# Attention in groups of two steps, scores from 64 rows, and all high parts of q and k made on the chip

## The chip, the core and the metric

The kernel runs on one core of one Trainium2 chip. The time is device microseconds of one launch, from the first instruction to the last. Five engines work side by side, each in the order of its own program: TensorE (PE: matmuls and transposes, with the weight load as a row of its own, PEld), VectorE (DVE), ScalarE (ACT), GpSimd (POOL) and SyncE (SP, which here issues loads). They wait for each other through semaphores. SP, ACT and POOL issue DMAs.

## The reference

Three layers in a chain, all in float32. Windowed attention with a linear bias by distance, over 4 batches, 8 heads, 576 rows and 64 columns a head:

```python
scores = scale * np.matmul(q, k.transpose(0, 1, 3, 2))
mask = (rel >= 0) & (rel < window)          # window = 128
scores = np.where(mask, scores + bias[None], -1000000000.0)
scores = scores - np.max(scores, axis=-1, keepdims=True)
attn = np.exp(scores)
attn = attn / (np.sum(attn, axis=-1, keepdims=True) + 1e-09)
return np.matmul(attn, v)
```

Its 2304 x 512 output goes through a top-1 mixture of 8 experts (each row picks the expert with the largest logit, 512 to 1024 to 512 with a relu, times the gate), and then through a dense mixture of 4 experts of the same size, summed with given shares of each row.

## The kernel before, in words

**Stages.** Attention comes first (up to some 164 us), with the routing of the top-1 layer worked out between its steps. Then come the top-1 experts, tile by tile of 128 rows, while the weights of the eight experts stream in through two slots, and from some 430 us on the dense layer in 24 units. The first expert's low parts and all of the second slot lie in memory that attention uses. The change edits the attention stage and the few lines behind it.

**Steps of attention.** A pair is two heads of a batch (16 pairs, `NP`). A pair has five steps (`QT`) of 128 query rows, the last of 64 (`ROWS`); a step is the same query rows of both heads, 80 steps in all (`DUOS`, index `j`). A step's keys are its own 128 and the 128 ahead of them, so its scores are 128 x 256 for each head, 128 x 128 in a pair's first step and 64 x 192 in the last.

Products of float32 are made from two parts: a value is rounded to the type fp32r, of which a matmul is one instruction (the high part), and the rest is the low part, one subtraction. q and k come turned, with 64 partitions for the 64 columns of a head, and doubled (`twice`): the same 64 rows stand on partitions 0 to 63 and on 64 to 127. The low part of q is put over its upper copy, so that one matmul over 128 rows adds q_low x k_high and q_high x k_high (L1602) and a second one the same with k's low part (L1603). The high parts of the pairs from the third on are fetched by a DMA of their own that rounds on its way (`load_qk_hi`, L570, on GpSimd's queue); from the twelfth pair on (`ACT_CASTS`) those of k are made by ScalarE (L914) instead. GpSimd subtracts (L587 for k, L593 for q). VectorE and ScalarE do the first pair at the start (L1124 to L1129, L864), ScalarE the high parts of the second.

A step goes through the engines in this order:

- TensorE: `scores` (four matmuls, two for each head, in bank j mod 2, both heads in one bank);
- VectorE: `mask_scores` (L1166), twice: scale, bias, mask and row minimum of the negated scores out of the bank;
- ScalarE: `soften` (L883), twice: exponential with the sums of the rows;
- TensorE: `turn_probs` (L1614): two or four transposes; ScalarE: `copy_turned` (L892) out of the bank;
- TensorE: `pv` (L1630): probabilities by v, the two heads on output partitions 0 to 63 and 64 to 127, each matmul in two passes;
- VectorE: `copy_heads` (L1178); TensorE: `back` (L1646): turns the heads back, with the gate's columns beside the identity, into banks 6 and 7; VectorE: `norm` (L1201, L1204) divides by the sums, a pair's first three steps and its last two.

**What sets the order.** Everything is written out by hand. TensorE's loop (L1667 to L1680) runs, for each j, the scores of step j, the turns of j - 2, pv of j - 4, back of j - 5. VectorE's and ScalarE's loops have the same counter, and VectorE's runs the steps of the routing at given distances behind a batch (`ROUTE`, `CHOICE`, `AHEAD`). GpSimd splits pair p once the scores of pair p - 2 are done (`scores_ready`, L579); between pairs it scatters the finished rows of a batch (`SCATTER_AFTER`, L636) and starts the loads of the first expert's weights (`HI_AFTER`). SP loads raw q and k of pair n + 1 once pair n - 1 is split (L480), and v of pair n once pv of pair n - 2 is done (L487); the two waits stand one behind the other on its queue.

Of the kernel before, what the change touches and what calls it, by code (L numbers as in the profile page):

```python
# [18 lines left out]
P = 128  # L19
F32 = mybir.dt.float32  # L20
# [49 lines left out]
OT_BUFFERS = 4  # L70
# [8 lines left out]
SOFT_DUOS = 4  # L79
BANKS = 2  # L80


def build(nc, qk, v_in, w_gate, weights, probs, out):
# [3 lines left out]
    with ExitStack() as ctx:  # L87
# [38 lines left out]
        qk_sb = place("qk_raw", [P, 2, 2, 2, S], F32, att)  # L126
        qkh = place("qk_split", [P, 3, 2, 2, S], F32R, att)
        kl = place("k_lo", [P, 2, 2, S], F32R, att)
# [5 lines left out]
        pt_sb = place("probs_t", [P, SOFT_DUOS, 4 * P], F32, att)  # L134
# [4 lines left out]
        ot_sb = place("heads_t", [P, OT_BUFFERS, P], F32, att)  # L139
# [112 lines left out]
        qk_hi = [sem(f"qk_hi{i}") for i in range(3)]  # L252
# [4 lines left out]
        k_split = sem("k_split")  # L257
        k_cast = sem("k_cast")
# [81 lines left out]
        PV_LAG = 4  # L340
        BACK_LAG = PV_LAG + 1
        LAGS = BACK_LAG + 1
# [5 lines left out]
        TURN_EARLY = DUOS + 3  # L348
        WARM_FIRST = 5
        WARM_SECOND = 5  # L350
        PIECES = [(1, 0), (1, 1), (0, 0), (0, 1)]
        SPLIT_AT = [PIECES[0:2], PIECES[2:4]]
# [3 lines left out]
        SHARE_AT = 18  # L356
        ACT_CASTS = 11
        ALIBI_AT = 8
        EXPS_AT = 4
# [6 lines left out]
        def raw_loads_of(n):  # L366
            return 16 if n < 2 else 16 + n // 2 * 32
# [65 lines left out]
        def batch_due(j, after):  # L433

            at = j - (QT * PAIRS + BACK_LAG) - after
            b = at // (QT * PAIRS)
            return [b] if at % (QT * PAIRS) == 0 and 0 <= b < B else []

        def pair_due(j, duo):

            n = (j - duo) // QT
            return [n] if (j - duo) % QT == 0 and 0 <= n < NP else []
# [3 lines left out]
        def _(sp):  # L446
            def load_qk(p, k):
                if p < 2:
                    sp.dma_start(qk_sb[:, k].rearrange("p a h s -> p (a h s)"),
                                 qk[:, bass.ds(p * (4 * S), 4 * S)]).then_inc(qk_in[k], 16)  # L450
                else:
                    sp.dma_start(qk_sb[:, k, 1].rearrange("p h s -> p (h s)"),
                                 qk[:, bass.ds(p * (4 * S) + 2 * S, 2 * S)]).then_inc(qk_in[k], 16)
                    sp.dma_start(qk_sb[0:DH, k, 0].rearrange("p h s -> p (h s)"),
                                 qk[0:DH, bass.ds(p * (4 * S), 2 * S)]).then_inc(qk_in[k], 16)
# [95 lines left out]
        def _(pool):  # L551
# [15 lines left out]
            def load_qk_hi(p):  # L567

                parts = 1 if p >= ACT_CASTS else 2
                pool.dma_start(qkh[:, hi_buffer(p), 0:parts].rearrange("p a h s -> p (a h s)"),  # L570
                               qk[:, bass.ds(p * (4 * S), parts * 2 * S)]).then_inc(qk_hi[hi_buffer(p)], 16)

            def split_qk(p, k):

                at = hi_buffer(p)
                if p == 1:
                    pool.wait_ge(second_hi, 2)
                else:
                    pool.wait_ge(scores_ready, (p - 1) * QT)  # L579
                if p + 1 < NP:  # L580
                    load_qk_hi(p + 1)
                if p > 1:
                    pool.wait_ge(qk_in[k], raw_loads_of(p))
                    pool.wait_ge(qk_hi[at], (p + 1) // 3 * 16)
                if p >= ACT_CASTS:
                    pool.wait_ge(k_cast, 2 * (p - ACT_CASTS + 1))
                g.tensor_tensor(kl[:, k], qk_sb[:, k, 1], qkh[:, at, 1].bitcast(F32),  # L587
                                ALU.subtract).then_inc(k_split, 1)

                pool.wait_ge(k_split, p)  # L590
                if p == 1:
                    pool.wait_ge(second_hi, 4)
# [1331 lines left out]
```

## Time and profile before

| | |
|---|---|
| runs | 1193.01, 1198.76, 1197.41 us, median 1197.41 |
| profiled execution | 1194.13 us, its span 1192.5 us |
| TensorE busy | 1165.0 us (98% of the span) |
| VectorE, ScalarE, GpSimd busy | 703.8, 436.6, 799.4 us |
| DMA | 181.75 MB, mean 152 GB/s |
| granted clock of TensorE | 0.998 |

The span reaches from the first to the last instruction of the profile. A busy share is a mean over stages with different limits. Matmuls overlap each other, and the length of one includes its way through the array, so a timeline is read by the distance from start to start, not by the length of one. The chain of waits follows the work that ended last back to what released each piece of it.

### The profile page before, as it was taken

To read this page: it belongs to the slowest core of one execution; us is meant where nothing else is said; L and a number is where in the kernel's file an instruction comes from. 1 tells how busy PE (TensorE), PEld (TensorE's weight loads), DVE (VectorE), ACT (ScalarE), POOL (GpSimd) and SP (SyncE) were. 2 spreads that over 40 slices of the span, in tenths; PEclk is the share of its full clock that TensorE was granted. 3 is DMA by queue.
4 is the path that set the end of the run, shared out by engine and by line. 5 is a ranking of instruction groups with operands and counts; after the bars stand their busy time and mean duration, and the time that the engine had idled before them with its cause. 6 is when DMAs were issued, how large, how long until landed. Compare 5 with 4: busy or idle time off the path is not lost.

```text
span 1192.5 us, 19315 instructions
## 1 busy us (share of the span) xinstructions
PE 1165.0 (98%) x6456; PEld 1019.9 (86%) x6457; DVE 703.8 (59%) x1589; ACT 436.6 (37%) x920; POOL 799.4 (67%) x541
## 2 busy tenths in 40 slices
PE   7999899999999999999999999999999999999996
PEld 6877777888878889999999999999999999999995
DVE  6777875222222266666666666666666666666664
ACT  6777741111211243333333333333333333333330
POOL 7568775666666766568668776587678676666662
PEclk9999999999999999999999999999999999999999
DMA  9998978788888521222212232122111221111111
GB/s 294 336 316 246 334 271 305 291 321 318 315 316 319 192 72 71 81 80 80 80 71 72 80 115 82 51 90 80 71 71 71 89 107 71 71 58 56 65 36 53
DMA packets 47853, 181.75 MB, mean 152 GB/s; under 512 B 10016, under 2 KB 16160, under 8 KB 32032
## 3 DMA queue, kind: packets, MB, share of 16 engines
q1 hardware_dynamic: 28880, 111.95, 26.9%
q0 software_dynamic: 9536, 56.64, 13.4%
q10 hardware_dynamic: 9360, 12.17, 2.9%
q8 instruction: 45, 0.74, 0.3%
q14 instruction: 32, 0.26, 0.1%
HBM read 161.45 MB, written 19.36 MB: 152 GB/s over the span
## 4 chain that ended last, share of the span: by engine, by line
PE 79%; DMA 7%; issue 5%; POOL 4%; DVE 2%; ACT 1%; POOLq 1%; SPq 0%; DVEq 0%; ACTq 0%
PE ps L1860 33%; PE ps L1803 29%; DMA w_raw<-weights 3%; PE ps L1717 3%; PE ps L1701 3%; PE ps L1630 3%; POOL w_split L647 3%; DMA w_split<-weights 3%; PE ps L1646 2%; PE ps L1614 2%; PE ps L1602 1%; DMA qk_raw<-q_k_turned 1%; PE ps L1603 1%; POOL k_lo L587 0%; PE ps L1756 0%
## 5 line engine op out<-in xcount | busy, mean ns | idle before, releaser
L1556 DVE SCALAR_TENSOR_TENSOR out_sums<-ps,share_token,out_sums 128x512 f32<-128x512 f32 x270 | 202.4, 750 | 130.7 <-PE ps L1860 129.4
L1803 PE MATMUL ps<-x_hi,w_hi 128*128 128x384 f32 x672 | 225.4, 335 | 1.2 <-DVE h_lo L1540 1.2
L1803 PE MATMUL ps<-x_lo,w_hi 128*128 128x384 f32 x672 | 225.4, 335 | 0.0
L1860 PE MATMUL ps<-w_hi,h_hi 128*128 128x512 f32 x576 | 225.4, 391 | 0.0
L1860 PE MATMUL ps<-w_hi,h_lo 128*128 128x512 f32 x576 | 225.1, 391 | 0.0
L1803 PE MATMUL ps<-x_hi,w_lo 128*128 128x384 f32 x672 | 225.1, 335 | 0.0
L1860 PE MATMUL ps<-w_lo,h_hi 128*128 128x512 f32 x576 | 225.0, 391 | 0.0
L765 POOL TENSOR_TENSOR w_lo<-w_raw,w_hi 128x1024 fp32r<-128x1024 f32 x48 | 115.2, 2400 | 157.1 <-ACT w_hi L1030 157.0
L647 POOL TENSOR_TENSOR w_split<-w_raw,w_split 128x2048 fp32r<-128x2048 f32 x30 | 137.9, 4601 | 65.0 <-DMA w_split<-weights 41.0
L1057 ACT ACTIVATE h_hi<-ps 128x384 fp32r<-128x384 f32 x192 | 90.3, 492 | 207.1 <-DVE ps L1525 152.9
L760 POOL TENSOR_TENSOR w_lo<-w_raw,w_hi 128x1024 fp32r<-128x1024 f32 x48 | 116.0, 2416 | 55.2 <-ACT w_hi L1041 55.2
L741 POOL TENSOR_TENSOR w_raw<-w_raw 128x256 f32<-128x256 f32 x188 | 138.7, 738 | 14.7
L1030 ACT CAST w_hi<-w_raw 128x1024 fp32r<-128x1024 f32 x47 | 49.5, 1053 | 261.2 <-PE ps L1860 261.2
L1803 PEld LDWEIGHTS ps<-x_hi,w_hi 128*128 128x128 f32 x672 | 126.3, 188 | 3.3 <-issue 1.5
L1803 PEld LDWEIGHTS ps<-x_hi,w_lo 128*128 128x128 f32 x672 | 126.2, 188 | 1.8
L1860 PEld LDWEIGHTS ps<-w_hi,h_lo 128*128 128x128 f32 x576 | 108.1, 188 | 22.7
L1860 PEld LDWEIGHTS ps<-w_lo,h_hi 128*128 128x128 f32 x576 | 108.2, 188 | 21.4
L1860 PEld LDWEIGHTS ps<-w_hi,h_hi 128*128 128x128 f32 x576 | 108.3, 188 | 21.2
L1803 PEld LDWEIGHTS ps<-x_lo,w_hi 128*128 128x128 f32 x672 | 126.2, 188 | 0.0
L1540 DVE SCALAR_TENSOR_TENSOR h_lo<-ps,h_hi 128x384 fp32r<-128x384 f32 x192 | 106.2, 553 | 12.8 <-ACT h_hi L1057 7.7
L1701 PE MATMUL ps<-w_split,x_t_hi 128*128 (+1 forms) x336 | 105.8, 396 | 4.6 <-DVE x_t_lo L1211 2.2
L1717 PE MATMUL ps<-w_split,h_t_hi 128*128 (+1 forms) x320 | 100.8, 396 | 0.7 <-DVE y L1232 0.7
(233 smaller groups left out, 1862.0 us busy)
## 6 DMA issues: line engine op xcount, KB each, us to landing
w_raw<-weights SPq DMA_DIRECT2D x80, 1024.0 KB, 4.8
w_split<-weights POOLq DMA_DIRECT2D x32, 1024.0 KB, 8.5
qk_split<-q_k_turned POOLq DMA_DIRECT2D x9, 1152.0 KB, 10.2
qk_raw<-q_k_turned SPq DMA_DIRECT2D x14, 576.0 KB, 6.4
v<-v_tiles SPq DMA_DIRECT2D x16, 320.0 KB, 5.6
y_sorted<-y ACTq DMA_DIRECT2D x20, 256.0 KB, 4.4
x_rows<-x_by_expert ACTq DMA_DIRECT2D x19, 256.0 KB, 5.1
x_by_expert<-zeros SPq DMA_DIRECT2D x16, 260.0 KB, 9.4
```

The source lines that it names most:

```text
L647: g.tensor_tensor(Wl[slot][:, c, :], raw[:, i % 2, :], Wh[slot][:, c, :].bitcast(F32), ALU.subtract).then_inc(split_done, 1)
L741: g.tensor_tensor(to, x, y, op).then_inc(w_sums, 1)
L760: g.tensor_tensor(Ul[u % 2][:, 3:7].rearrange("p o x -> p (o x)"), raw[:, sums_at(u), 0:4 * KC * P], Uh[u % 2][:, 3:7].rearrange("p o x -> ...
L765: g.tensor_tensor(W2l[u % 2][:].rearrange("p f x -> p (f x)"), raw[:, u % 2, 4 * KC * P:UNIT], W2h[u % 2][:].rearrange("p f x -> p (f x)") ...
L1030: a.copy(W2h[u % 2][:].rearrange("p f x -> p (f x)"), raw[:, u % 2, 4 * KC * P:UNIT]).then_inc(w2_hi, 1)
L1057: a.activation(Hh[u % 2][:, f, half * HALF_T:(half + 1) * HALF_T], ps[:, bank, 0:HALF_T], ACT.Relu).then_inc(h2_hi, 1)
L1540: v.scalar_tensor_tensor(out=Hl[u % 2][:, f, cols], in0=ps[:, bank, 0:HALF_T], scalar=0.0, in1=Hh[u % 2][:, f, cols].bitcast(F32), op0=ALU ...
L1556: v.scalar_tensor_tensor(out=a_, in0=ps[:, 4 + t % 3, :], scalar=share_, in1=a_, op0=ALU.mult, op1=ALU.add).then_inc(acc_done, 1)
L1701: last = mm(ps[:, half, :], x[:, c, :], part(w, half, c * HALF), start=(k == 0), stop=(k == 3 * DC - 1))
L1717: last = mm(ps[:, y_bank(i), :], h[:, f, :], part(w, 2 + half, f % n * D), start=(f == 0 and k == 0), stop=(f == 2 * n - 1 and k == 2))
L1803: last = mm(ps[:, bank, 0:HALF_T], wt[:, w, c * P:(c + 1) * P], xt[:, c, x, :], start=(k == 0), stop=(k == 3 * KC - 1))
L1860: last = mm(ps[:, 4 + t % 3, :], ht[:, f, t * P:(t + 1) * P], wt[:, f, :], start=(k == 0), stop=(k == n - 1))
```

## The change

Attention is run in groups of two steps (`GROUPS`, index `i`): for each i TensorE runs the scores of group i, the turns of i - 2 (`TURN_LAG`), pv of i - 3 (`PV_LAG`), back of i - 4 (`BACK_LAG`), two steps of each. VectorE masks the group's first heads and then its second heads, and copies the heads of two steps in one instruction. ScalarE softens the first heads, copies the turned probabilities of the group two back, and softens the second heads.

q and k are no longer doubled: partitions 0 to 63 hold the first head of a pair and 64 to 127 the second. A step's scores are three products for each head (high x high, high x low, low x high), each over 64 rows, alternating between the heads. Each head of a group has a bank of its own, from three banks in turn (0, 1, 4); pv has one bank (5), and so have the ranks. Raw q and k of a pair are one load of 576 KB. No high part is fetched; GpSimd makes those of every pair from the third on, in halves of 288 columns, each followed by its subtraction.

The routing steps move to groups (`ROUTE`, `CHOICE`, `AHEAD`). The warm-up matmuls ahead of the second head's first scores now stand ahead of the scores of groups 1 and 2. The diff, cut to its core:

```diff
-        PV_LAG = 4
+        TURN_LAG = 2
+        PV_LAG = 3
         BACK_LAG = PV_LAG + 1
...
             def load_qk(p, k):
-                if p < 2:
-                    sp.dma_start(qk_sb[:, k].rearrange("p a h s -> p (a h s)"),
-                                 qk[:, bass.ds(p * (4 * S), 4 * S)]).then_inc(qk_in[k], 16)
-                else:
...
+                sp.dma_start(qk_sb[:, k].rearrange("p a s -> p (a s)"),
+                             qk[:, bass.ds(p * (2 * S), 2 * S)]).then_inc(qk_in[k], 16)
...
             def split_qk(p, k):
...
                 else:
+                    pool.wait_ge(qk_in[k], (p // 2 + 1) * 16)
                     pool.wait_ge(scores_ready, (p - 1) * QT)
-                if p + 1 < NP:
-                    load_qk_hi(p + 1)
...
+                for a_ in range(2):
+                    for first in range(0, S, S // 2):
+                        cols = slice(first, first + S // 2)
+                        if p > 1:
+                            g.tensor_copy(qkh[:, at, a_, cols], qk_sb[:, k, a_, cols]).then_inc(hi_cast, 1)
+                            pool.wait_ge(hi_cast, 4 * (p - 2) + 2 * a_ + first // (S // 2) + 1)
+                        done = g.tensor_tensor(qkl[:, k, a_, cols], qk_sb[:, k, a_, cols], qkh[:, at, a_, cols].bitcast(F32),
+                                               ALU.subtract)
+                done.then_inc(qk_lo, 1)
...
-            for j in range(DUOS + LAGS):
...
+            for i in range(GROUPS + BACK_LAG):
...
+                if i < GROUPS:
+                    for j in steps_of(i):
+                        soften(j, 0)
+                if i == 0:
+                    cast(1, 0, slice(0, S), second_hi)
+                if 0 <= i - TURN_LAG < GROUPS:
+                    for j in steps_of(i - TURN_LAG):
+                        copy_turned(j)
+                if i < GROUPS:
+                    for j in steps_of(i):
+                        soften(j, 1)
...
-            def copy_heads(j):
...
+            def copy_heads(i):
+
+                w = group_at(2 * i + 1) + ROWS[(2 * i + 1) % QT]
+                if i >= 2:
+                    dve.wait_ge(back_done, 2 * (i - 1))
+                dve.wait_ge(pv_done, 2 * i + 2)
+                v.tensor_copy(ot_sb[:, i % 2, 0:w], ps[:, PV_BANK, 0:w]).then_inc(heads_copied, 1)
...
-            CHOICE = {13: (most_rows, choose, exchange), 14: (name_places, name_first), 18: (exchange_counts, exchange_rows)}
-            AHEAD = {9: (miss,), 10: (jumps,), 11: (reaches,)}
-            ROUTE = {3: (shift, pick, mark), 5: (gate_sum, gate_share), 7: (count,), 8: (add_ranks, put)}
+            CHOICE = {5: (most_rows, choose, exchange), 6: (name_places, name_first), 8: (exchange_counts, exchange_rows)}
+            AHEAD = {5: (miss, jumps), 6: (reaches,)}
+            ROUTE = {0: (shift,), 1: (pick, mark), 2: (gate_sum, gate_share), 3: (count, add_ranks), 4: (put,)}
...
+            def scores(i):
+
+                pe.wait_ge(scores_masked, 4 * i - 2 + 2 * BANKS)
+                for j in steps_of(i):
...
+                    qh, kh, ql, kl = qkh[:, at, 0], qkh[:, at, 1], qkl[:, k, 0], qkl[:, k, 1]
+                    for x, (q_, k_) in enumerate(((qh, kh), (qh, kl), (ql, kh))):
+                        for hd in range(2):
+                            last = mm(ps[0:m, score_bank(i, hd), col:col + w], q_[hd * DH:(hd + 1) * DH, t * P:t * P + m],
+                                      k_[hd * DH:(hd + 1) * DH, first:first + w], start=(x == 0), stop=(x == 2))
+                    last.then_inc(scores_ready, 1)
...
+            for i in range(GROUPS + BACK_LAG):
+                if i in (1, 2):
+                    for k in range(WARM_SECOND):
+                        mm(ps[:, PV_BANK, 0:2 * P], ident[:], mask[:], start=True, stop=True)
+                if i < GROUPS:
+                    scores(i)
+                if 0 <= i - TURN_LAG < GROUPS:
+                    for j in steps_of(i - TURN_LAG):
+                        turn_probs(j)
+                if 0 <= i - PV_LAG < GROUPS:
...
+                    for j in steps_of(i - PV_LAG):
+                        pv(j)
...
+                if 0 <= i - BACK_LAG < GROUPS:
+                    for j in steps_of(i - BACK_LAG):
+                        back(j)
...
```

## Rows read from the trace of the kernel before

**Rows 1.** Page, part 1: busy us, share of the span, instructions.

```profile
PE 1165.0 (98%) x6456; PEld 1019.9 (86%) x6457; DVE 703.8 (59%) x1589; ACT 436.6 (37%) x920; POOL 799.4 (67%) x541
```

**Rows 2.** Windows: length, busy us by engine, granted clock, DMA share, GB/s.

```profile
40.00:60.00 20.00, 20.00 (x192) 16.05 (x188) 14.91 (x75) 15.57 (x56) 13.37 (x8) 1.00 1.08 339
...
120.00:140.00 20.00, 17.01 (x158) 13.60 (x156) 16.56 (x76) 15.39 (x53) 16.43 (x12) 1.00 0.97 327
```

**Rows 3.** Timeline of TensorE over a pair: start us, us, instructions.

```profile
34.98 0.33 PE L1602 MATMUL ps<-qk_split 128*128 128x128 f32 x1
35.15 0.28 PE L1603 MATMUL ps<-k_lo,qk_split 128*128 128x128 f32 x1
...
35.48 0.62 PE L1614 MATMUL ps<-ident,scores_probs 128*128 128x128 f32 x4
...
38.97 0.28 PE L1603 MATMUL ps<-k_lo,qk_split 128*128 128x256 f32 x1
...
39.32 0.38 PE L1614 MATMUL ps<-ident,scores_probs 128*128 128x128 f32 x2
39.63 0.66 PE L1630 MATMUL ps<-probs_t,v 128*64 128x128 f32 x8
40.21 0.51 PE L1646 MATMUL ps<-ident_gate,heads_t 128*128 128x144 f32 x2
...
42.53 0.25 PE L1603 MATMUL ps<-k_lo,qk_split 128*64 128x192 f32 x1
...
42.81 0.60 PE L1614 MATMUL ps<-ident,scores_probs 128*128 128x128 f32 x4
...
43.94 0.33 PE L1602 MATMUL ps<-qk_split 128*128 128x128 f32 x1
```

**Rows 4.** Waits of the weight load, 20 to 100 us: total us, times, longest.

```profile
PEld ps L1646 <- issue: 4.5, 26, 0.2
PEld ps L1630 <- ACT probs_t L892: 3.7, 22, 0.2
PEld ps L1630 <- issue: 2.4, 14, 0.2
```

**Rows 5.** GpSimd's groups by line and shape: busy us, mean ns, idle before.

```profile
L741 POOL TENSOR_TENSOR w_raw<-w_raw 128x256 f32<-128x256 f32 x188 | 138.7, 738 | 14.7
...
L760 POOL TENSOR_TENSOR w_lo<-w_raw,w_hi 128x1024 fp32r<-128x1024 f32 x48 | 116.0, 2416 | 55.2 <-ACT w_hi L1041 55.2
...
L587 POOL TENSOR_TENSOR k_lo<-qk_raw,qk_split 128x1152 fp32r<-128x1152 f32 x15 | 39.8, 2653 | 17.3 <-DMA qk_raw<-q_k_turned 8.5 <-ACT qk_split L914 4.4 <-DMA qk_split<-q_k_turned 4.3
L593 POOL TENSOR_TENSOR qk_split<-qk_raw,qk_split 64x1152 fp32r<-64x1152 f32 x15 | 39.6, 2640 | 1.2
L636 POOL DMA_INDIRECT x_by_expert<-x,token_place x20 | 23.3, 1164 | 10.7 <-DVE token_place L1304 4.7 <-issue 4.3 <-POOL x L624 1.1
...
L775 POOL CAST w_hi<-w_raw 128x1024 fp32r<-128x1024 f32 x1 | 1.0, 1036 | 0.1
L770 POOL CAST w_hi<-w_raw 128x768 fp32r<-128x768 f32 x1 | 0.8, 829 | 3.1 <-PE ps L1717 3.1
```

**Rows 6.** Chain of waits, 0 to 30 us: start us, us, what.

```profile
0.95 5.29 DMA qk_raw<-q_k_turned
...
8.33 0.30 PE ps L1602
...
17.07 0.26 PE ps L1602
```

**Rows 7.** Chain of waits from the last scores on.

```profile
157.22 0.09 PE ps L1603
...
163.81 0.39 PE ps L1646 x2
...
191.18 4.61 POOL w_split L647
...
348.03 4.60 POOL w_split L647
```

More of the change, by code:

```diff
@@ L251, in build @@
         back_done = sem("back_done")
-        qk_hi = [sem(f"qk_hi{i}") for i in range(3)]
+        hi_cast = sem("hi_cast")
         first_k = sem("first_k")
@@ L431, in y_bank, with batch_due, pairs_due @@
             return 6 if second_early(i) else 5
[L433 to L442, printed above, removed]
+        def batch_due(i, after):
+            at = i - (QT * PAIRS // 2 - 1 + BACK_LAG) - after
+            b = at // (QT * PAIRS // 2)
+            return [b] if at % (QT * PAIRS // 2) == 0 and 0 <= b < B else []
+        def pairs_due(i, t, lag):
+            return [n for n in range(NP) if (n * QT + t) // 2 + lag == i]
         @block.sync
@@ L859, in _, with cast, soften @@
             act.sem_inc(aux_moved, 16 * (EARLY + 1))
[L861 removed]
+            def cast(n, a_, cols, done):
                 act.wait_ge(qk_in[n % 2], 16)
[L864 to L871 removed]
+                a.copy(qkh[:, hi_buffer(n), a_, cols], qk_sb[:, n % 2, a_, cols]).then_inc(done, 1)
+            for first, end in FIRST_COLS:
+                cast(0, 0, slice(first, end), first_q)
+            cast(1, 1, slice(0, S), second_hi)
+            def soften(j, hd):
                 n, t = divmod(j, QT)
                 w, m = window(t)[1], ROWS[t]
[L875 removed]
+                if j == 0 and hd == 0:
                     act.wait_ge(den_set, 1)
[L877 removed]
+                if t == 0 and hd == 0 and n >= 2:
                     act.wait_ge(den_summed, n - 1)
[L879 to L886 removed]
+                slot = (2 * j + hd) % (2 * SOFT_DUOS)
+                act.wait_ge(scores_masked, mask_count(j, hd))
+                ins = a.activation(sp_sb[0:m, slot, 0:w], sp_sb[0:m, slot, 0:w], ACT.Exp,
+                                   bias=low[0:m, slot:slot + 1], scale=-1.0,
+                                   accum_out=den[0:m, n % 2, t, hd, 0:1])
+                if hd == 1:
+                    ins.then_inc(probs_ready, 1)
             def copy_turned(j):
@@ L1375, in _ @@
                     alibi(H - 1)
-                for b in batch_due(j, 0):
+                for b in batch_due(i, 0):
                     sum_logits(b)
                 for after, steps in ROUTE.items():
-                    for b in batch_due(j, after):
-                        for step in steps:
-                            step(b)
+                    for b in batch_due(i, after):
+                        if b < B - 1:
+                            for step in steps:
+                                step(b)
```

239 lines of the change are left out of this document (84 added, 155 removed).

## The prediction

> **What bounds the kernel now.** I read the page first: TensorE is busy for 1165.0 of a span of 1192.5 us [rows 1], but that is a mean over stages, so the next view is the table of windows over the attention stage, the only one that the diff edits. From 40 to 60 us TensorE counts as busy for the whole 20.00 us at granted clock 1.00, VectorE for 14.91, ScalarE for 15.57, GpSimd for 13.37, and the DMA share is 1.08: the DMA engines are full beside a full TensorE. From 120 to 140 us TensorE drops to 17.01 [rows 2]. So two things can bound attention: TensorE's own order of work in the undisturbed stretch, and late q and k in the disturbed one.
>
> The timeline of TensorE over one pair of heads gives the size of both. The first score matmul of a pair starts at 34.98 us, that of the next pair at 43.94: 8.96 us for five steps [rows 3]. In the chain of waits the first scores start at 8.33 us, those of the second pair at 17.07, and the last ones end at 157.22 + 0.09 = 157.31 us [rows 6, 7]. Fifteen undisturbed pairs from 17.07 would end at 17.07 + 15 x 8.96 = 151.5 us. So 5.8 us are lost to waits, and the rest is TensorE's own length, 8.96 us a pair.
>
> What comes behind moves with the end of attention. The last matmul of attention starts at 163.81 us; then the chain runs over the routing tables to the first GpSimd split at 191.18 us, and over an alternation of weight loads and splits to the one at 348.03 [rows 7], from where TensorE has the chain. The split weights lie in attention's memory and need the last batch's tables, so nothing of this can start sooner than attention ends. I count a microsecond of attention as a microsecond of the whole.
>
> **The change part by part.** Durations are from the profiled execution: 1194.13 us, its span 1192.5 and 1.6 around it. The median of the runs shown is 1197.41, 3.3 us above it; I add that at the end.
>
> *Scores.* Before, a step has two matmuls of 128 rows for each of two heads, four slots one behind the other. After, three of 64 rows for each head, six in all, alternating between partitions 0 to 63 and 64 to 127 and between two banks. A slot of today: in the first step of a pair from 35.15 to 35.48 us, three slots, 0.110 each (128 columns move); in a full step from 38.97 to 39.32, 0.117 each (256 columns); in the 64-row step from 42.53 to 42.81, 0.093 [rows 3]. The first step moves half the columns and costs nearly the same, so there the load of the 128 weight columns sets the slot. One slot in each step of a pair is 0.110 + 3 x 0.117 + 0.093 = 0.554 us. If the two heads run side by side, the step takes three slots: -0.554 x 16 pairs = -8.9 us. If one waits for the other, six: +2 x 0.554 x 16 = +17.7 us. Those are both ends. I take three slots, by the nearest row: the eight products of probabilities and v, which put two heads on two halves of the output columns, take from 39.63 to 40.21 us, 0.58 for eight [rows 3]; 0.17 of that is the pause ahead of them [rows 4], so 0.05 each. A back matmul of about as many columns (144) takes from 40.21 to the next work some 0.12 to 0.13 for each of its two passes. Two halves of the array overlap there; here the halves are rows instead of columns.
>
> The Trainium skill (TensorEngine Tiling (Array Packing), Key Properties) says that different tiles can load weights and multiply in parallel, which gives the three slots. The Trainium skill (TensorE: Matmul & The Clock Gate, LDWEIGHTS) says against it that a weight load goes by its columns, whatever its rows: two loads of 64 rows and 128 columns cost two full loads unless they overlap, and by that alone the sum would be that of rival 1. The 0.110 us slot agrees with a bound by columns; no row here has two loads on different rows.
>
> *Pauses at a change of the kind of work.* In 80 us (8.9 pairs) the weight load sits idle 6.1 us ahead of the probabilities-v products (36 times) and 4.5 us ahead of the back products (26 times), about 0.17 each [rows 4]: 1.2 us a pair. Groups of two steps meet these half as often: -0.6 us a pair. The 64-row scores are a new kind, with a pause ahead of and behind them in each of 2.5 groups a pair if they behave likewise: at the share in which today's changes pause, +0.6. I take 0. The ends: -0.6 x 16 = -9.4 if the new kind pauses nowhere, and as much above zero if the 64-column step pauses too.
>
> *Waits for q and k.* No high part is fetched any more and q and k come once instead of doubled; the full DMA engines of [rows 2] lose most of their attention traffic, and GpSimd no longer waits for them. What GpSimd does instead for a pair: four casts and four subtractions of 288 columns. Casts of 768 and 1024 columns take 829 and 1036 ns, so 0.81 ns a column and 0.44 us for 288; subtractions of 256 and 1024 take 738 and 2416, so 0.81 us for 288 [rows 5]. Four of each are 5.0 us, some 5.4 with the eight hand-overs. Before: 2.65 + 2.64 and a DMA issue. It has the time of a pair of scores, about 8.4 us. In four pairs two or three scatters of 1.16 us [rows 5] and their gaps follow, up to 4 us: 9.4 once, 8 the next time, so the split is late by no more than about 2 us in a slack of 3. The raw loads wait for the split of the pair before the last and on the SP queue behind the wait for the finished values; values lag three groups now instead of four steps, so the load is issued about two steps later, with half of the bytes and a quieter queue, and still ahead of the split. So the 5.8 us go. Next late is VectorE: routing steps are now bunched in one group, behind four masks and a copy, and what is queued behind them there are the next masks, for which ScalarE's exponentials and the scores two groups on wait. I set 2.5 us for it, less than half of today's loss. Net -3.3 (from -5.8 to +1).
>
> *Copies.* VectorE copies heads once a group, ScalarE loses the casts of the later pairs: both have room today (14.91 and 15.57 of 20 us), nothing on the path, 0. If TensorE went down to 7.5 us a pair, ScalarE with its 7.0 would be next.
>
> *Start.* The first load (5.29 us on the chain [rows 6]) has half of the bytes, and the first split is cut at 256 columns rather than at a head; against that, warm-up matmuls run twice and the first turn comes two groups behind. -1.0 (from -2.5 to +1).
>
> *Tail.* From the last score to the last back matmul are today 164.2 - 157.3 = 6.9 us [rows 7]. Afterwards the last group waits for its own four masks, four exponentials, turns, copy: +2.0 (from 0 to +3.5, half of today's tail).
>
> Sum: -8.9 + 0 - 3.3 + 0 - 1.0 + 2.0 = -11.2 us. 1194.1 - 11.2 = 1182.9 for an execution like the profiled one, 1186 beside the median.
>
> **The rivals.**
> 1. *The two heads' scores run one behind the other* (the slower side). Its place is the weight load: 128 columns for each of six loads a step. For it: the 0.110 us slot of a step that moves only 128 columns. Against it: the overlap in the probabilities-v products, though their loads have only 64 columns. +17.7 - 2.3 (the other terms) = +15.4: 1213 beside the median. The point from which it decides: 2.3 / (16 x 0.554) = 0.26, so above 4.26 slots a step the change loses.
> 2. *Half an overlap*, 4.5 slots (the moves overlap and the loads in part): +0.5 x 0.554 x 16 = +4.4, less 2.3: +2.1, 1199.5. Then fetching less was worth only the 5.8 us of waits, as TensorE hides the rest.
> 3. *Side by side and without new pauses*: -11.2 - 9.4 = -20.6, 1177. For it: back to scores and scores to turn show no pause today. Against it: a switch to half of the array does.
>
> **How the numbers follow.** Forecast 0.54, rival 1 0.22, rival 2 0.15, rival 3 0.09. The likeliest one's own range is 1180 to 1193 (stalls, start and tail at half of their ends). The range that should hold 8 in 10 reaches down into rival 3 and up to just under rival 1's centre: 1174 to 1211. About 0.5% (6 us) is what a measurement of this kernel tells from no change. Faster: 0.50 of the forecast, 0.09 of rival 3, 0.01 of rival 2 = 0.60. Slower: nearly all of rival 1 and a quarter of rival 2: 0.25. The rest, 0.15, is within.
>
> **What would show it.** In the changed kernel's TensorE timeline: six score matmuls of a full step in about 0.35 us (0.7 means rival 1, 0.53 rival 2); the period from pair to pair near 8.4 us (10.1 in rival 1, 7.8 in rival 3); idle weight load ahead of the scores, as many as groups; GpSimd casts of 0.44 and subtractions of 0.81 us, and no wait of the scores for them; the last back matmul near 152 us and the first split behind the tables near 180. The prediction is wrong at its root if the slots of the scores are not three, and wrong in its second term if TensorE waits for VectorE's masks in most groups, as the chain would then pass through masks and exponentials instead of matmuls.

## The result, and the profile after

The changed kernel takes 1185.71 us, the median of 5 runs (1184.22 to 1187.70), beside 1197.41 us (1193.01 to 1202.05) for the kernel before on the same chip: a ratio of 0.9909, 95% interval 0.9880 to 0.9938. The profiled execution took 1185.71 us with a span of 1183.9; that of before was one of its shorter ones, 1194.13 us with 1192.5. So the medians differ by 11.7 us and the two traces by 8.4. What follows explains the traces.

The page's first part and its DMA packets (before: [rows 1], and 181.75 MB):

```profile
PE 1159.6 (98%) x6626; PEld 1014.9 (86%) x6627; DVE 695.2 (59%) x1549; ACT 428.1 (36%) x908; POOL 779.6 (66%) x613
...
DMA packets 44718, 162.90 MB, mean 138 GB/s; under 512 B 9568, under 2 KB 15712, under 8 KB 30304
```

Windows, with columns as in [rows 2]: two of attention, one behind it.

```profile
40.00:60.00 20.00, 20.00 (x223) 15.98 (x222) 16.19 (x79) 16.00 (x60) 11.09 (x19) 1.00 0.54 157
120.00:140.00 20.00, 20.00 (x225) 16.12 (x222) 16.36 (x85) 15.35 (x58) 11.52 (x20) 1.00 0.94 346
200.00:220.00 20.00, 20.00 (x92) 16.49 (x92) 4.55 (x7) 2.42 (x5) 11.72 (x5) 0.91 0.78 288
```

The DMA share in the first is 0.54 instead of 1.08, and TensorE, which had 17.01 busy us from 120 to 140, now has 20.00. The third has no stall, but a granted clock of 0.91.

TensorE's timeline, start and us. An x2 row is both heads' matmul of one product, which is one slot.

```profile
38.56 0.33 PE L1589 MATMUL ps<-qk_hi 64*128 64x128 f32 x2
...
41.83 0.29 PE L1632 MATMUL ps<-ident_gate,heads_t 128*128 128x144 f32 x1
42.05 0.38 PE L1589 MATMUL ps<-qk_hi 64*128 64x256 f32 x2
42.27 0.28 PE L1589 MATMUL ps<-qk_lo,qk_hi 64*128 64x256 f32 x2
42.39 0.28 PE L1589 MATMUL ps<-qk_hi,qk_lo 64*128 64x256 f32 x2
...
55.48 0.33 PE L1589 MATMUL ps<-qk_hi 64*128 64x128 f32 x2
...
116.75 0.33 PE L1589 MATMUL ps<-qk_hi 64*128 64x128 f32 x2 [1.98 <-POOL qk_lo L585]
...
151.21 0.80 PE L1632 MATMUL ps<-ident_gate,heads_t 128*128 128x144 f32 x4
```

The same place in the kernel before:

```profile
38.72 0.29 PE L1646 MATMUL ps<-ident_gate,heads_t 128*128 128x144 f32 x1
38.75 0.38 PE L1602 MATMUL ps<-qk_split 128*128 128x256 f32 x1
```

A slot of 256 columns takes 0.117 us (42.27 to 42.39; four of them in 0.47), as a whole 128-row slot did in [rows 3]. A step has three. The first slot of a group is longer, 0.22 us (42.05 to 42.27), but so was the first slot of a step before, 0.21 us (38.75 to 38.97 in [rows 3]). The pause at the new kind of work stands ahead of it: from the last step back to the first score 0.22 us pass (41.83 to 42.05), where it was 0.03 before (38.72 to 38.75). Between 38.56 and 55.48 lie two pairs: 8.46 us a pair, before 8.96. One wait stands out, 1.98 us for the split of pair 13. The last step back ends at 151.21 + 0.80 = 152.01, before at 164.2.

Waits of the weight load from 20 to 100 us, which answer to [rows 4] (L1618 is probabilities times v, L1632 the step back, L1601 the turns, L1589 the scores), and GpSimd's two new groups, which answer to [rows 5]:

```profile
PEld ps L1618 <- issue: 3.2, 19, 0.2
PEld ps L1632 <- issue: 3.0, 17, 0.2
PEld ps L1601 <- issue: 0.8, 5, 0.2
PEld ps L1589 <- issue: 0.8, 4, 0.2
```

```profile
L585 POOL TENSOR_TENSOR qk_lo<-qk_raw,qk_hi 128x288 fp32r<-128x288 f32 x60 | 47.8, 798 | 8.7 <-ACT qk_hi L856 4.2
L583 POOL CAST qk_hi<-qk_raw 128x288 fp32r<-128x288 f32 x56 | 24.0, 428 | 29.8 <-DMA qk_raw<-q_k_turned 25.4 <-PE ps L1589 4.4
```

The chain of waits (start, us, what) at the start and behind attention, for [rows 6, 7]:

```profile
7.27 0.95 PE ps L1589 x12
8.23 2.35 PE ps L1655 x10
...
11.49 2.36 PE ps L1655 x10
...
172.47 4.62 DMA x_rows<-x_by_expert
...
178.51 8.64 DMA x_rows<-x_by_expert
...
188.58 8.91 DMA x_rows<-x_by_expert
```

In [rows 7] the chain behind attention ran over GpSimd's splits. Now it runs over three loads of rows for the expert tiles. TensorE's waits for those rows behind attention, first in the changed kernel, then in the kernel before (total us, times, longest):

```profile
PE ps L1647 <- DMA x_rows<-x_by_expert: 4.0, 3, 1.5
```

```profile
PE ps L1662 <- DMA x_rows<-x_by_expert: 0.6, 1, 0.6
```

Attention ends 12.2 us earlier, but the span is only 8.6 us shorter. A table of two stamps of each trace places the difference: the start of the last step back, the start of the first dense product, and the time between them (us; time and ratio to the kernel before from the timed runs). The runs come from two chips: beside weights later, rows ahead, casts first and the fetch with gaps, the kernel before took 1195.3 us, beside the others 1197.1 to 1198.7, so times are compared by their ratios.

| run | last step back | first dense | between | span | time | ratio, 95% |
|---|---|---|---|---|---|---|
| before | 163.9 | 432.3 | 268.4 | 1192.5 | 1197.4 | 1 |
| changed | 151.7 | 424.8 | 273.1 | 1183.9 | 1185.7 | 0.9909 (0.9880 to 0.9938) |
| changed, again | 154.1 | 427.7 | 273.6 | 1186.7 | 1186.9 | 0.9900 (0.9864 to 0.9935) |
| head by head | 156.2 | 431.6 | 275.4 | 1190.7 | 1189.6 | 0.9928 (0.9902 to 0.9954) |
| four slots | 159.2 | 426.7 | 267.5 | 1185.8 | 1189.4 | 0.9918 (0.9885 to 0.9951) |
| step by step | 161.4 | 432.9 | 271.5 | 1192.0 | 1193.8 | 0.9969 (0.9953 to 0.9984) |
| fetch again | 167.8 | 436.6 | 268.8 | 1196.9 | 1199.4 | 1.0015 (0.9993 to 1.0036) |
| fetch, with gaps | 154.3 | 428.4 | 274.1 | 1188.6 | 1186.9 | 0.9918 (0.9885 to 0.9951) |
| fetch behind | 157.3 | 431.0 | 273.7 | 1191.2 | 1188.0 | 0.9899 (0.9865 to 0.9932) |
| casts first | 151.2 | 422.5 | 271.3 | 1181.6 | 1185.5 | 0.9915 (0.9885 to 0.9945) |
| no second warm-up | 155.3 | 429.7 | 274.4 | 1188.8 | 1188.6 | 0.9928 (0.9913 to 0.9943) |
| weights later | 156.5 | 427.7 | 271.2 | 1186.8 | 1184.6 | 0.9894 (0.9862 to 0.9925) |
| rows ahead | 151.8 | 420.6 | 268.8 | 1179.7 | 1183.2 | 0.9886 (0.9854 to 0.9918) |
| rows and weights | 153.7 | 427.2 | 273.5 | 1186.3 | 1185.2 | 0.9879 (0.9847 to 0.9911) |

273.1 less 268.4 is 4.7 us given back between attention and the dense part; the dense part itself is 1.1 us shorter (759.1 for 760.2). -12.2 + 4.7 - 1.1 = -8.6. Of the 4.7, the two profiles show 2.8 as more waits (all waits of TensorE from attention's end to the first dense product: 9.3 for 6.5 us) and about 1.8 as the granted clock of 0.91 over 20 us.

### The profile page after: what moved, and what is told of

It is laid out like the page before. It is cut to its first block, busy times and chain, and to the rows that moved or that the text cites. A ratio compares the mean times of both kernels' runs of the same rounds, so it can differ in the third digit from the quotient of the medians.

```text
span 1183.9 us, 19555 instructions
## 1 busy us (share of the span) xinstructions
PE 1159.6 (98%) x6626; PEld 1014.9 (86%) x6627; DVE 695.2 (59%) x1549; ACT 428.1 (36%) x908; POOL 779.6 (66%) x613
## 4 chain that ended last, share of the span: by engine, by line
PE 93%; DVE 2%; DMA 2%; issue 1%; POOL 1%; POOLq 0%; ACT 0%; ACTq 0%; DVEq 0%
PE ps L1855 33%; PE ps L1798 29%; PE ps L1711 9%; PE ps L1695 8%; PE ps L1618 3%; PE ps L1601 3%; PE ps L1589 3%; PE ps L1632 2%; DMA x_rows<-x_by_expert 2%; PE ps L1722 1%; PE ps L1647 1%; PE ps L1750 0%; PE ps L1655 0%; DVE w_split L1402 0%; POOL qk_lo L585 0%
```

## The experiments

Every run starts from the changed kernel. None leaves out part of the computation. The edits are shown in short form.

**Do the two heads' matmuls need to alternate?** Head by head:

```diff
-for x, (q_, k_) in enumerate(((qh, kh), (qh, kl), (ql, kh))):
-    for hd in range(2):
+for hd in range(2):
+    for x, (q_, k_) in enumerate(((qh, kh), (qh, kl), (ql, kh))):
```

> The six score matmuls of a step run head by head (three of the upper 64 rows, then three of the lower 64) instead of alternating; nothing else changes. Theory (two matmuls of different row halves share one slot only when they stand next to each other): a step then has four to six slots instead of three. A slot costs 0.554 us over a pair (prediction), there are 16 pairs, so one slot more is +8.9 us and three more are +26.6 us. In the trace a full step's six matmuls then take 0.47 to 0.70 us instead of 0.35 us, and the period of a pair grows from about 8.5 us to 9.1 to 10.2 us. I expect about five slots, +18 us against the changed kernel (1186 to 1204). Rival (64-row matmuls simply cost half a slot each, in whatever order): no change, 1184 to 1188 us, six matmuls still in 0.35 us.

TensorE's timeline of that run, with one pair of weight loads (PEld):

```profile
39.80 0.34 PE L1589 MATMUL ps<-qk_hi 64*128 64x128 f32 x2
...
43.40 0.20 PEld L1589 LDWEIGHTS ps<-qk_lo,qk_hi 64*128 64x128 f32 x2
...
43.63 0.29 PE L1589 MATMUL ps<-qk_hi,qk_lo 64*128 64x256 f32 x2
43.75 0.28 PE L1589 MATMUL ps<-qk_hi 64*128 64x256 f32 x2
...
56.75 0.33 PE L1589 MATMUL ps<-qk_hi 64*128 64x128 f32 x2
```

I was wrong on the order. In the program three matmuls of one head now stand ahead of three of the other, yet the records show them in pairs, 0.117 us apart, and two pairs take 16.95 us (16.92 before the edit). So the rows don't have to alternate in the program for three slots. The Trainium skill (TensorEngine Tiling (Array Packing), Key Properties) says that different tiles load weights and multiply independently; the trace agrees. The rival's reason, that a 64-row matmul simply costs half a slot, fails too: the two loads of a pair last 0.19 us each and 0.20 together (43.40), so they lie side by side. The run's time, 1189.6 us, is above the rival's 1188, but its ratio is within the interval of the changed kernel; its trace has attention 4.5 us later, 1.2 of it at the start and 3.0 in a stretch of lower clock behind the 1.9 us wait for pair 13.

**What is a slot worth?** The fourth product, low by low, added:

```diff
-enumerate(((qh, kh), (qh, kl), (ql, kh)))
+enumerate(((qh, kh), (qh, kl), (ql, kh), (ql, kl)))
-start=(x == 0), stop=(x == 2)
+start=(x == 0), stop=(x == 3)
```

> The scores get the fourth product too (low by low part, both heads side by side), so that a step has four slots instead of three; nothing else changes. It prices the largest term of the prediction the other way round: a slot at 0.554 us over a pair, 16 pairs, +8.9 us. Theory (TensorE sets the pace, a slot costs what its columns cost): eight score matmuls of a full step in 0.47 us instead of 0.35 us, the period of two pairs 16.9 + 1.1 = 18.0 us, 1193 to 1197 us against 1186 for the changed kernel. Rival (the slots' gain was slack, other engines set the pace of a group): a period under 17.4 us, under 1190 us.

```profile
40.35 0.33 PE L1589 MATMUL ps<-qk_hi 64*128 64x128 f32 x2
...
58.39 0.33 PE L1589 MATMUL ps<-qk_hi 64*128 64x128 f32 x2
```

Two pairs take 18.04 us for 16.92: 0.56 us a slot and pair, 9.0 over 16 pairs. The price in the prediction was 0.554. The rival's period is excluded. But the time missed my range: 1189.4 us, 2.5 above the changed kernel on the same chip. The table shows where the rest went: attention ends 7.5 us later than in the first trace of the changed kernel, and the stretch behind it is 5.6 us shorter, with 2.1 us of waits for rows instead of 4.0. In span, 1185.8 for 1183.9, a microsecond of attention was worth about a quarter of one here; against the second trace of the changed kernel (last step back at 154.1, span 1186.7) it was worth nothing.

**What does grouping by kind save?** Turn, product with v and step back run step by step inside a group:

```diff
-for j in steps_of(i - TURN_LAG): turn_probs(j)
-for j in steps_of(i - PV_LAG): pv(j)
-for j in steps_of(i - BACK_LAG): back(j)
+for s in range(2):
+    turn_probs(2 * (i - TURN_LAG) + s); pv(2 * (i - PV_LAG) + s); back(2 * (i - BACK_LAG) + s)
```

> Inside a group the turns, the products with v and the steps back run step by step (turn, pv, back, turn, pv, back) instead of kind by kind; scores stay grouped, lags and buffers are the same. That is three more changes of kind in each of 40 groups. Theory (a change of kind costs TensorE a pause, and grouping halved them): in the trace of the changed kernel 19 pauses of 0.17 us stand ahead of pv and 17 ahead of the step back in the 23 groups between 20 and 100 us, 5 ahead of turns; so about 0.3 us more a group and 40 groups: +12 us against the changed kernel, 1194 to 1202 us, with about 35 pauses each ahead of pv and back in the same stretch. Rival (the pauses are slack which other waits take up when they go): within 4 us of the changed kernel, 1182 to 1190 us.

```profile
PEld ps L1618 <- issue: 5.4, 32, 0.2
PEld ps L1632 <- issue: 4.3, 25, 0.2
```

The pauses come back (32 for 19, 25 for 17), and two pairs take 17.83 us, 0.46 a pair more: 7.3 us over 16 pairs, where 12 were expected. 1193.8 us is 7 to 8 above the changed kernel and just under the range that I gave. The theory's mechanism holds; I had sized the pauses too high.

**Is it the fetch that paid?** The high parts are fetched again by GpSimd's queue, and GpSimd only subtracts:

```diff
+if p + 1 < NP: load_qk_hi(p + 1)
+if p > 1: pool.wait_ge(qk_hi[at], (p + 1) // 3 * 16)
 for a_ in range(2):
     for first in range(0, S, S // 2):
-        if p > 1: g.tensor_copy(qkh[...], qk_sb[...]).then_inc(hi_cast, 1); pool.wait_ge(hi_cast, ...)
         done = g.tensor_tensor(qkl[...], qk_sb[...], qkh[...], ALU.subtract)
```

> The high parts of q and k of every later pair are fetched again by GpSimd's own DMA queue (576 KB a pair, one pair ahead) and GpSimd only subtracts; the 56 casts of 428 ns go away. Theory (TensorE sets the pace of attention, the casts and the saved traffic lie beside it): within 3 us of the changed kernel (1183 to 1189 us), DMA share in attention back up from about 0.55 to about 0.7 to 0.8, and the period of a pair unchanged near 8.5 us; the one 2.0 us wait of TensorE for a split may shrink, since each split is 1.7 us shorter. Rival 1 (the saved traffic is what paid): the waits for q and k come back, +3 us or more, 1189 us or more. Rival 2 (GpSimd's casts cost something): 2 us or more faster.

My theory fell: 1199.4 us, the whole gain is gone. But not by late q and k: TensorE waits 0.8 us for splits, but 5.8 us for VectorE's masks and 3.3 for its marks of the chosen experts, from which the ranks are made. The timelines of GpSimd, VectorE and TensorE in that run show why (start, us); below them the window behind it.

```profile
71.24 0.57 POOL L572 DMA_DIRECT2D qk_hi<-q_k_turned  x1 [7.97 <-PE ps L1594]
71.55 3.38 DVE L1293 TENSOR_TENSOR token_row<-token_row,onehot 128x40 f32<-128x40 f32 x1
71.83 3.04 POOL L590 TENSOR_TENSOR qk_lo<-qk_raw,qk_hi 128x288 fp32r<-128x288 f32 x4
...
75.59 0.58 PE L1594 MATMUL ps<-qk_hi 64*128 64x256 f32 x2 [2.13 <-DVE neg_max L1159]
```

```profile
75.00:80.00 5.00, 4.41 (x33) 3.70 (x34) 3.69 (x22) 4.64 (x17) 0.00 (x0) 0.66 0.86 264
```

A multiplication of 40 columns, 0.20 us long at 151.3 us of the same trace, starts while GpSimd issues the fetch and ends at 74.93, just behind the last of four subtractions at 74.87. I call that a hold. The next masks queue behind it, TensorE runs dry, and the granted clock behind that is 0.66. There are five such holds in the run, of 2.59 to 3.41 us; no VectorE instruction of the routing takes over 0.81 in the first trace of the changed kernel. The waits (9.9 us, against 2.2 in the changed kernel) and the granted clock (0.91, 0.83 and 0.83 over 40 to 60, 60 to 80 and 100 to 120 us: some 8.6 us) account for the 16.1 us by which attention ends later. Three runs take this apart.

**Gaps.** The same fetch, but GpSimd waits for each subtraction before it issues the next:

```diff
+if (a_, first) != (1, S // 2): done.then_inc(hi_cast, 1); pool.wait_ge(hi_cast, ...)
```

> As the run that fetches the high parts again, but GpSimd waits for each of its four subtractions of a pair before it issues the next, instead of issuing the four in one row; the fetched bytes are the same. In that run the row of four lasted 3.05 us, and five short VectorE instructions of the routing, whose operands lie in SBUF, took 2.6 to 3.4 us each beside such rows; TensorE then waited 5.8 us for VectorE and ran at half clock behind it. Theory (the unbroken row of subtractions holds VectorE off, the fetch itself costs nothing): no VectorE instruction of the routing over 1 us, the 5.8 us wait gone, 1184 to 1190 us. Rival 1 (the fetch costs, by traffic or by GpSimd's issuing of DMAs): 1196 us or more, as in that run, even without long VectorE instructions. Rival 2 (a short gap doesn't let VectorE in, only a cast does): the long VectorE instructions stay, 1196 us or more.

```profile
65.40 0.57 POOL L573 DMA_DIRECT2D qk_hi<-q_k_turned  x1 [4.47 <-DMA qk_raw<-q_k_turned]
65.56 1.30 DVE L1297 TENSOR_TENSOR token_row<-token_row,onehot 128x40 f32<-128x40 f32 x1
65.99 3.45 POOL L591 TENSOR_TENSOR qk_lo<-qk_raw,qk_hi 128x288 fp32r<-128x288 f32 x4
```

The same instruction, again started during the issue, is let go after the first subtraction: 1.30 us (four holds of 0.99 to 1.30, a little over the 1 us that I allowed). No wait for VectorE is left, and the time is 1186.9 us with all the fetched bytes. Neither rival holds.

**An unbroken row without a fetch.** The four casts first, then the four subtractions in one row:

```diff
-for each half: cast; wait; subtract
+for each half: cast
+wait
+for each half: subtract
```

> Nothing is fetched and all casts stay on GpSimd, but the four casts of a pair come first and the four subtractions follow in one row, instead of cast and subtraction in turn. Same instructions, same bytes. Theory (the row of subtractions holds VectorE off): VectorE instructions of 2.5 us and more beside the rows, TensorE waits for VectorE by several us with a lower clock behind them, 1192 to 1202 us. Rival (the casts instead of the fetch are what pays): within 3 us of the changed kernel, 1183 to 1189 us, no long VectorE instructions.

```profile
114.77 0.72 DVE L1319 TENSOR_TENSOR chosen<-rows_after_two,chosen 128x1 f32<-128x1 f32 x1
```

My theory in that form fell too. The row is as unbroken (113.18 to 116.22), VectorE's instructions fall inside it, and none waits longer than about one subtraction. The time is that of the changed kernel. So the row alone is not the cause; the fetch's issue directly ahead of it is needed.

**The issue behind the row.** Fetch and row as in the slow run, but the next pair's fetch is issued after the subtractions:

```diff
-if p + 1 < NP: load_qk_hi(p + 1)      # ahead of the four subtractions
+if 1 < p < NP - 1: load_qk_hi(p + 1)  # behind them; pair 2's stays ahead
```

> As the run that fetches the high parts again (1199.4 us), with the same fetch and the same unbroken row of four subtractions, but GpSimd issues the fetch for the next pair behind the row instead of right ahead of it. Theory (a VectorE instruction that comes while GpSimd issues a DMA is held until the unbroken row behind the issue has ended): nothing is held over 1.4 us (0.6 us of an issue and one subtraction), 1184 to 1190 us. Rival 1 (any fetch by GpSimd's queue costs): 1196 us or more. Rival 2 (a high part that is issued 3 us later comes late): a wait of GpSimd for the fetched part and of TensorE for the split, 1190 us or more, without long VectorE instructions.

1188.0 us: no hold over 0.8 us in attention, and undisturbed pairs of 8.46 us. What attention loses is at its end, where the last fetches stand behind weights: GpSimd waited 11.7 us for fetched parts from 100 to 150 us and TensorE 3.2 for splits, which is the second rival in small. So not the bytes, not the casts and not the row alone cost 13 us, but a DMA issue of GpSimd directly ahead of an unbroken row of its subtractions, in the path of VectorE's routing. The Trainium skill (SBUF — State Buffer, Who interferes with whom) says that a VectorE instruction with two SBUF inputs and a GpSimd one that reads SBUF shut each other out for one whole instruction. The casts-first run agrees (0.72 us beside subtractions of 0.78), and so does the kernel before, where four VectorE instructions of the routing took 1.42 to 2.44 us, each until one subtraction of 2.6 us had ended. The fetch-again run does not: there four of the five holds lasted until the fourth subtraction and one until the third. Why an instruction that comes during the issue isn't let in between them stays open.

**The start.** The two later sets of warm-up matmuls left out (`WARM_SECOND = 0`):

> The two sets of five warm-up matmuls on TensorE ahead of the second and third group of scores are left out; nothing that the output needs changes. In the trace of the changed kernel they stand on the chain of waits with 2.35 us each, at 8.23 and 11.49 us. Theory A (they only lengthen the start): the first pv comes up to 4.7 us earlier, 1181 to 1184 us. Theory B (they fill time in which the turns of the first group wait for ScalarE, which is busy 4.00 of 4 us from 18 to 22 us): 0 to 1.5 us faster. Theory C (without them the granted clock falls to its lower level in the start): a granted clock near 0.5 in some stretch between 8 and 25 us, and 1186 us or more. I think B likeliest.

```profile
10.00:15.00 5.00, 2.02 (x17) 1.64 (x16) 1.99 (x13) 3.33 (x14) 4.49 (x7) 0.83 0.51 123
15.00:20.00 5.00, 5.00 (x31) 4.11 (x31) 2.00 (x14) 4.38 (x17) 3.22 (x6) 0.50 0.61 209
```

I held B likeliest; C came. TensorE was busy 2.02 of 5 us, and then the granted clock was 0.50, the lower level (1.2 GHz), from 15 to 20 us. The third pair starts at 23.63 instead of 21.63 us. The 4.7 us on the chain are no loss that can be saved by leaving them out.

**The wait for pair 13.** GpSimd's wait for the choice of the expert behind that split:

```diff
-HI_AFTER = {12: (0,), 14: (1, 2), 15: (3,)}
+HI_AFTER = {13: (0,), 14: (1, 2), 15: (3,)}
```

> GpSimd waits for the choice of the first expert, and issues the first of its weights, after the split of pair 13 instead of ahead of it. In the trace of the changed kernel GpSimd stood idle 3.76 us there, the split of pair 13 came late and TensorE waited 2.0 us for it; in three other runs the same wait of 1.5 to 1.9 us was followed by a stretch of 0.5 to 0.74 granted clock over about 5 us. Theory: the wait of TensorE for a split goes, and the clock stays at 1.00 through attention: 2 us less where no dip followed, up to 5 us less where one did; 1181 to 1184 us. Rival (the wait only moves, to the next group or to the rows behind attention): 1185 us or more.

```profile
PE ps L1589 <- POOL qk_lo L585: 4.5, 1, 4.5
```

The rival's half came true in the trace: the wait for pair 13 is gone, and one of 4.5 us for pair 15 stands in its place. GpSimd issued two loads of weights at 121.00 us, 1.0 behind the load of the last pair's q and k, instead of at 124.10, 2.5 behind it. That load took 12.2 us instead of 5.8, and GpSimd waited 10.2 us for it. (With the weights issued behind the last split, in the run with rows and weights below, it took 7.1.) The time, 1184.6 us, can't be told from the changed kernel's.

**Rows ahead.** The fourth tile's rows into the other buffer right behind the third's, and the fifth's one tile earlier:

```diff
 load_rows(EARLY, (scattered, 16 * RT))
+load_second(EARLY + 1)
-xt_high(EARLY, True)
+xt_high(EARLY, True, 2)
 ...
-xt_high(EARLY + 1, True)
+xt_high(EARLY + 1, False)
```

> Behind attention the rows of the fourth tile are loaded right after those of the third, into the other rows buffer, ahead of the weights that the arrival of the third tile's rows sets free, and those of the fifth tile one tile earlier; nothing else changes. In the trace of the changed kernel TensorE waited 4.0 us for these rows in three waits (0.6 us in the kernel before), whose loads took 4.6, 8.6 and 8.9 us, and the granted clock was 0.91 between 200 and 220 us, some 1.8 us. Theory (this is where 4.6 us of attention's 12.2 us were given back): waits for rows under 1.5 us, clock near 1.00 there, 1181 to 1183 us. Rival (the weights come later by what the rows come earlier, and TensorE waits for them instead): 1185 us or more, a wait for split weights in the place of that for rows.

TensorE's waits from 152 to 240 us:

```profile
PE ps L1656 <- DMA x_rows<-x_by_expert: 1.6, 1, 1.6
PE ps L1704 <- POOL w_split L639: 1.0, 1, 1.0
```

Both sides had a part: the waits for rows fall from 4.0 to 1.6, 1.0 for weights comes up, and the granted clock from 200 to 220 us is 1.00. Attention ends as in the changed kernel (151.8 and 151.7), and the stretch behind it is 268.8 us long, as before the change (268.4). That closes the 4.7 us, in this one trace (1181.6 us, one of the run's shorter executions). In time it is 1183.2 us; the interval of its ratio overlaps those of the changed kernel, so its 4.2 us less of span are what one trace shows, and the timed runs don't settle whether it beats the changed kernel. It clearly beats the kernel before.

**Rows and weights.** The same, with `HI_AFTER = {13: (0,), 15: (1, 2, 3)}`:

> The run with the second rows load ahead (1183.2 us), and with it GpSimd waits for the choice of the first expert after the split of pair 13, and issues the second to fourth part of its weights only behind the split of the last pair, so that they don't stand ahead of the last pair's q and k in the DMA queues (which made GpSimd wait 10.2 us for them in the run that moved the first part alone). Theory: the 2.0 us wait of TensorE for the split of pair 13 goes and none comes in its place: 1180 to 1182 us, about 2 us below the run with the rows alone, 4 to 5 us below the changed kernel. Rival (the weights then come late for the first tiles behind attention): a wait for split weights between 152 and 165 us, 1183 us or more.

```profile
PE ps L1704 <- POOL w_split L639: 4.0, 3, 2.5
PE ps L1656 <- DMA x_rows<-x_by_expert: 3.9, 2, 2.5
```

The wait for pair 13 is gone, and none replaces it up to the last scores. The rival's price came, but not where it said: no wait for split weights stands between 152 and 165 us. Of the 4.0 us, 0.9 come at 192 us and 3.2 from 340 to 346 us. The gain was lost earlier, at the end of attention: a wait of 2.5 us at 151.9 for the first rows behind it (their load took 4.1 us, in the changed kernel 2.5), and a granted clock of 0.65 to 0.67 from 150 to 160 us. 1185.2 us, no better than the rows alone.

**The changed kernel once more**, on the chip of the runs with four slots, with the fetch behind the row, and with rows and weights:

> The changed kernel once more, unaltered, to stand on the same chip as the three runs beside it. I expect 1184 to 1188 us, one wait of TensorE of about 2 us for the split of pair 13 and about 4 us of waits for the rows behind attention.

1186.9 us, with a 1.9 us wait for pair 13 and 4.4 us for rows, as expected. Attention ended 2.4 us later than in the first trace, and the stretch behind it was as long.

## Why the prediction was right, and where it wasn't

- *Scores.* Right in mechanism and size: three slots a step, and 0.56 us for a slot over a pair where it said 0.554. One reading was off without consequence: the pause of 0.17 us in the eight products of probabilities and v lies behind them, not ahead.
- *Pauses at a change of kind.* Right at 0 for the sum: 8.46 us a pair is 8.96 - 0.554 + 0.05. By the waits alone the sum would be lower: 10.6 us in 80 of [rows 4] against 7.8 now. Most of the new kind's pause is not among those waits: it is the 0.22 us from a step back to the scores where there was 0.03, over 2.5 groups a pair about 0.5 us. So the rival without new pauses fell. (Its end of the range, -0.6 x 16, is -9.6 and not -9.4.)
- *Waits for q and k.* The step read the loss wrongly and named the wrong stall. TensorE's waits in the kernel before, from 17 to 158 us:

```profile
PE ps L1614 <- ACT probs_t L892: 2.5, 5, 0.6
PE ps L1602 <- POOL qk_split L593: 1.5, 1, 1.5
```

Only 1.5 of the 5.8 us were a wait for q and k (for pair 13, as afterwards). 2.5 were waits for ScalarE's copies of the turned probabilities, each behind one of its casts of k in the later pairs, and about 1.5 were work: the matmuls of the ranks, half a microsecond for each of three batches (9.51 us for the pair from 61.86 to 71.37), which the changed kernel still has. There the waits are 0.2 for ScalarE and one of 2.0 for the split of pair 13, because GpSimd waited 3.8 us for the choice of the expert ahead of it. So waits fell by 1.8 us, none of it by earlier q and k, and VectorE's bunched routing holds nothing up. That -3.3 did little harm to the sum is luck.
- *Copies.* Put at 0 because both engines have room, and they still have (16.00 and 16.19 of 20 us). But the 2.5 us just named belong here: a busy share doesn't show that a single cast of 0.66 us stood ahead of a copy that TensorE waited for.
- *Start and tail.* First scores 1.06 us earlier, as said. The second pair comes 3.0 earlier (14.09 for 17.07), as turns and products lag two and three groups, and the same work returns in the tail: 152.01 - 141.33 = 10.7 us for 6.9, +3.8, above the upper end of +3.5. No run undoes the halved first load or the later turns alone, so the 3.0 are not divided between them.
- *Attention together.* -12.2 against a sum of -11.2, with the terms shifted among themselves: fifteen pairs at -0.50 are -7.5, the second pair's start -3.0, the third pair another -2.0 (7.54 us behind the second, where the same distance later is 9.55), the waits -1.8, the tail +3.8. These make -10.5; the rest isn't divided further. The last back matmul was forecast near 152 and the first split behind the tables near 180; they came at 152.0 and 178.9.
- *"A microsecond of attention is a microsecond of the whole"* is the step that failed. Both chains of work behind attention start from its end, but how they collide doesn't keep. In the kernel before, the load of the fifth tile's rows was issued at 199.50 us, ahead of GpSimd's two weight loads at 200.2 and 200.8, and landed in 2.8 us:

```profile
199.50 0.35 ACTq L931 DMA_DIRECT2D x_rows<-x_by_expert  x1
200.24 1.09 POOL L692 DMA_DIRECT2D w_split<-weights  x2
```

In the changed kernel it is issued at 188.58, behind those at 188.0 and 188.5, and takes 8.9:

```profile
187.98 1.09 POOL L684 DMA_DIRECT2D w_split<-weights  x2
188.58 0.34 ACTq L919 DMA_DIRECT2D x_rows<-x_by_expert  x1
```

That, the waits around it and the granted clock behind it gave back 4.7 of 12.2 us; the run with the rows ahead, in its trace, has them again. With the fourth product in the scores the load is ahead again (195.49, weights from 195.62 on) and lands in 3.0; there 5.6 of 7.5 us went the other way.
- *The forecast of the time* was 1186 and the median 1185.7, but by two misses that offset each other: the profiled execution took 1185.7 instead of 1182.9, 2.8 us more, and the median lies at that execution instead of 3.3 us above it.
- *Not seen:* that the way in which GpSimd gets the high parts decides over 13 us. The prediction asked whether GpSimd has the time and whether bytes are saved. The run with the fetch has more time on GpSimd and is no faster than the kernel before.

## What to carry to other kernels

Ahead of a shorter stage, list the transfers that its end releases and the order in which they reach the queues: the gain arrives only if that order keeps, and here a small load issued just behind big ones, with the lower clock that followed, took back more than a third of it. Where two engines exclude each other, the length of the exclusion counts and not the busy time: look for short instructions of one that last as long as an instruction of the other's, or a row of them. Before calling a loss a wait for data, ask the trace whom the bounding engine waited for, wait by wait. An edit with several parts is best taken apart by undoing each one alone, since undoing the part that looked neutral cost the whole gain here.

## What the runs showed of the hardware

- Matmuls on the two row halves, three and three in the program, ran in pairs all the same, 0.117 us a pair of 64-row matmuls of 256 columns, their two weight loads side by side in 0.20 us.
- From a step back over 128 rows to the first score over 64 rows 0.22 us passed (median of 23 groups from 20 to 100 us), to the first score over 128 rows 0.03 (median of 43 steps).
- A VectorE instruction of 0.20 us lasted 3.38 us when it started during a 0.57 us DMA issue of GpSimd that four subtractions followed; 1.30 us with a wait between the subtractions; about one subtraction without the issue.
- The same wait of TensorE of 1.9 to 2.0 us for the split of pair 13, at 115 to 118 us, was followed by a granted clock of 1.00 in the first trace of the changed kernel, and of 0.50 from 120 to 125 us in the head-by-head run, which cost that one 3.0 us. The runs don't show what decides it.
